# A fused attention, gated MLP and mixture-of-experts kernel: the second product of two expert tiles in halves, with other TensorE work placed between or moved

**Profiler page.** How to read it: one execution, slowest core, us unless ns; L and a number is a source line. 1 busy time by engine, 2 the same in 40 slices (tenths; PEclk the granted TensorE clock), 3 DMA queues, 4 the chain that set the end, 5 groups by cost and what they waited for, 6 DMA issues and landing times.

```text
span 866.8 us, 15264 instructions
## 1 busy us (share of the span) xinstructions
PE 842.8 (97%) x4983; PEld 754.6 (87%) x4984; DVE 385.9 (45%) x735; ACT 298.5 (34%) x694; POOL 217.5 (25%) x196
## 2 busy tenths in 40 slices
PE   6989999999999999999999999999999999999995
PEld 6877899999999999999999999998788888888884
DVE  5878732542263236225422632434224644664351
ACT  5767621322222131212221222335223545453430
POOL 4267899202001100200020001250741111110100
PEclk9999999999999999999999999999999999999999
DMA  6887860010002000200010002206163554655100
GB/s 203 250 305 258 299 240 1 1 50 24 1 1 73 1 1 2 74 1 0 25 49 1 1 37 98 98 25 231 41 251 102 179 216 145 210 191 199 51 18 20
DMA packets 38448, 86.08 MB, mean 99 GB/s; under 512 B 4014, under 2 KB 13230, under 8 KB 38000
## 3 DMA queue, kind: packets, MB, share of 16 engines
q1 hardware_dynamic: 33344, 70.79, 23.9%
q0 software_dynamic: 3360, 10.23, 3.3%
q10 hardware_dynamic: 1680, 4.21, 1.3%
HBM read 71.06 MB, written 14.94 MB: 99 GB/s over the span
## 4 chain that ended last, share of the span: by engine, by line
PE 92%; DMA 2%; DVE 2%; ACT 1%; issue 1%; POOL 1%; SPq 0%; POOLq 0%; ACTq 0%; DVEq 0%
PE ps L955 26%; PE ps L957 26%; PE ps L956 26%; PE ps L900 3%; PE ps L1108 2%; PE ps L920 2%; DMA kt<-kT 1%; PE ps L896 1%; PE ps L1000 1%; PE ps L908 1%; PE ps L1026 1%; DMA xT_rows<-xo 1%; PE ps L997 1%; ACT pr L679 1%; PE ps L1142 0%
## 5 line engine op out<-in xcount | busy, mean ns | idle before, releaser
L955 PE MATMUL ps<-xn_hi,GV_hi 128*128 128x384 f32 x576 | 198.2, 344 | 0.4 <-ACT pr L679 0.4
L957 PE MATMUL ps<-xn_hi,GV_lo 128*128 128x384 f32 x576 | 193.0, 335 | 0.0
L956 PE MATMUL ps<-xn_lo,GV_hi 128*128 128x384 f32 x576 | 192.9, 335 | 0.0
L1264 DVE TENSOR_TENSOR silu<-sig,ps 128x384 f32<-128x384 f32 x72 | 39.9, 554 | 176.3 <-ACT sig L727 175.8
L955 PEld LDWEIGHTS ps<-xn_hi,GV_hi 128*128 128x128 f32 x576 | 108.3, 188 | 2.9 <-ACT pr L679 0.5
L956 PEld LDWEIGHTS ps<-xn_lo,GV_hi 128*128 128x128 f32 x576 | 108.3, 188 | 1.9
L957 PEld LDWEIGHTS ps<-xn_hi,GV_lo 128*128 128x128 f32 x576 | 108.1, 188 | 0.0
L733 ACT ACTIVATE h_hi<-ps 128x384 fp32r<-128x384 f32 x72 | 35.4, 491 | 158.8 <-DVE ps L1269 158.8
L957 PE MATMUL ps<-Wo_hi,h_lo 128*128 128x512 f32 x216 | 85.5, 396 | 0.0
L956 PE MATMUL ps<-Wo_lo,h_hi 128*128 128x512 f32 x216 | 85.3, 395 | 0.0
L955 PE MATMUL ps<-Wo_hi,h_hi 128*128 128x512 f32 x216 | 84.2, 390 | 0.3 <-issue 0.3
(11 more groups left out here) (164 smaller groups left out, 1418.3 us busy)
## 6 DMA issues: line engine op xcount, KB each, us to landing
EW_raw<-w SPq DMA_DIRECT2D x32, 1024.0 KB, 6.0
vt<-vW SPq DMA_DIRECT2D x32, 192.0 KB, 4.4
qraw<-qT SPq DMA_DIRECT2D x16, 288.0 KB, 3.5
kt<-kT SPq DMA_DIRECT2D x16, 288.0 KB, 3.8
xT_rows<-xo SPq DMA_DIRECT2D x16, 288.0 KB, 3.8
xc<-xT_rows SPq DMA_DIRECT2D x6, 768.0 KB, 6.0
y_rows<-ysb SPq DMA_DIRECT2D x6, 768.0 KB, 4.1
vt<-vW SPq DMA_DIRECT2D x16, 128.0 KB, 3.4
```

Of the source, the lines that this page charges most:

```text
L955: nc.tensor.matmul(out, a_hi, b_hi, start=start, stop=False)
L956: nc.tensor.matmul(out, a_hi, b_lo, start=False, stop=False)
L957: return nc.tensor.matmul(out, a_lo, b_hi, start=False, stop=stop)
L1264: nc.vector.tensor_tensor(silu[:], sig[f % 2][:], ps[:, G_BANK + f % 2, 0:CH], ALU.mult).then_inc(silu_ready, 1)
```

**Timings so far.**

- time, three runs: 866.67, 869.9, 870.51 us; median 869.9 us
- the profiled execution: 868.48 us, span 866.8 us
- TensorE matmul busy: 842.8 us, 97% of the span
- TensorE weight load busy: 754.6 us, 87%
- VectorE, ScalarE, GpSimd busy: 385.9, 298.5, 217.5 us
- chain of waits that ended last: 92% TensorE, 2% DMA, 2% VectorE
- mean granted TensorE clock: 0.992
- DMA: 99 GB/s over the span

**Reference program.**

```python
def _moe2_ref(x, w_gate, w1, w2):          # x: 2304 x 512, 8 experts, hidden 1024
    logits = x @ w_gate
    expert_idx = np.argmax(logits, axis=1)
    ...                                    # probs = softmax(logits)
    gate_w = probs[np.arange(N), expert_idx]
    for e in range(E):
        mask = expert_idx == e
        ...
        h = np.maximum(x[mask] @ w1[e], 0.0)
        out[mask] = gate_w[mask, None] * (h @ w2[e])
    return out

def reference(**kwargs):
    attn_out = _attn_ref(**attn_kwargs)    # 4 x 8 heads x 576 x 64, each key window is 64 long
    ...                                    # to 2304 x 512
    x = _moe_ref(x=x, **moe_kwargs)        # rms norm, silu(x @ w_gate) * (x @ w_val) @ w_out, hidden 1536
    return _moe2_ref(x=x, **moe2_kwargs)
```

**Patch.** The second product of a tile now waits for the halves of the transposed hidden rows one by one, and signals `o_half` after its first half; ScalarE may write the first half of `h2T_hi` for the next tile once `o_half` has come, and the second once `o_psum` has. The table of ids stands between the halves of tile 0's second product. For the second to last tile, the last tile's transposes stand between its halves. The table of gates moves from behind tile 2's first product to between tile 1's transposes and tile 2's rows. On VectorE, the low parts of tile 0's hidden rows come ahead of the making of the rows of the id table, the gates are read earlier, and the last tile's low parts stand around the output of the second to last tile.

```diff
--- before.py
+++ after.py
@@ -284,7 +284,7 @@
         rank_ready, table_ready, late_logits = sem("rank_ready"), sem("table_ready"), sem("late_logits")
         head_table, head_rows, head_ids, head_read = sem("head_table"), sem("head_rows"), sem("head_ids"), sem("head_read")
         route_step = sem("route_step")
-        xsT_psum, h_psum, hT_psum, o_psum = sem("xsT_psum"), sem("h_psum"), sem("hT_psum"), sem("o_psum")
+        xsT_psum, h_psum, hT_psum, o_half, o_psum = sem("xsT_psum"), sem("h_psum"), sem("hT_psum"), sem("o_half"), sem("o_psum")
 
         mask_ready, max_ready, rden_ready, p_ready = sem("mask_ready"), sem("max_ready"), sem("rden_ready"), sem("p_ready")
         rrms_ready, xn_ready, silu_ready, h_ready = sem("rrms_ready"), sem("xn_ready"), sem("silu_ready"), sem("h_ready")
@@ -813,7 +813,7 @@
             def hidden_T_hi(s):
                 for j in range(2):
                     act.wait_ge(hT_psum, done(2 * s + j + 1))
-                    act.wait_ge(o_psum, done(s))
+                    act.wait_ge((o_half, o_psum)[j], done(s))
                     nc.scalar.activation(h2T_hi[:, KD * j:KD * (j + 1), :].rearrange("p k t -> p (k t)"),
                                          ps[:, HT_BANK + j, :], ACT.Copy).then_inc(h2T_hi_ready, 1)
 
@@ -877,7 +877,7 @@
 
         @blk.tensor
         def _(pe):
-            for s_ in (s_ready, pt_ready, o_ready, misc_ready, g_ready, v_ready, h_used, xsT_psum, h_psum, hT_psum, o_psum, rank_ready):
+            for s_ in (s_ready, pt_ready, o_ready, misc_ready, g_ready, v_ready, h_used, xsT_psum, h_psum, hT_psum, o_half, o_psum, rank_ready):
                 pe.sem_inc(s_, LEAD)
 
             def mean_squares(c, event):
@@ -1108,16 +1108,19 @@
                         last = nc.tensor.transpose(ps[:, HT_BANK + j, k * P:(k + 1) * P], hrow[:, m * P:(m + 1) * P], ident[:])
                     last.then_inc(hT_psum, 1)
 
-            def second_product(s, e):
-                pe.wait_ge(h2T_ready, done(2 * s + 2))
+            def second_product(s, e, ks=slice(0, KF2)):
                 pe.wait_ge(osb_ready, done(s))
-                for k in range(KF2):
+                for k in range(ks.start, ks.stop):
                     if k % (KF2 // 2) == 0:
+                        pe.wait_ge(h2T_ready, done(2 * s + 1 + k // (KF2 // 2)))
                         pe.wait_ge(w2_split, 2 * e + 1 + k // (KF2 // 2))
                     last = three(ps[:, O2_BANK, :], (h2T_hi[:, k, :], h2T_lo[:, k, :]),
                                  (moving(EW_hi, 1, e, k, slice(0, D)), moving(EW_lo, 1, e, k, slice(0, D))),
                                  k == 0, k == KF2 - 1)
-                last.then_inc(o_psum, 1)
+                    if k == KF2 // 2 - 1:
+                        last.then_inc(o_half, 1)
+                if ks.stop == KF2:
+                    last.then_inc(o_psum, 1)
 
             def last_rows_T(t):
 
@@ -1149,12 +1152,14 @@
                 if left >= 1:
                     then = expert_of(s + 1)
                     first_product(s + 1, (v + 1) % 2, 0, then)
-                hidden_T(s)
-                if left >= 1:
+                    hidden_T(s)
                     first_product(s + 1, (v + 1) % 2, 1, then)
                 if left >= 2:
                     rows_T(s + 2, (v + 2) % DEEP, loads)
-                second_product(s, here)
+                second_product(s, here, slice(0, KF2 // 2))
+                if left == 1:
+                    hidden_T(s + 1)
+                second_product(s, here, slice(KF2 // 2, KF2))
 
             first_product(0, 0, 0, 0)
             for t in range(TPC):
@@ -1166,9 +1171,11 @@
             first_product(1, 1, 0, 0)
             hidden_T(0)
             first_product(1, 1, 1, 0)
+            second_product(0, 0, slice(0, KF2 // 2))
             into_table(TABLE_BANK, row_id[:], 2)
-            second_product(0, 0)
+            second_product(0, 0, slice(KF2 // 2, KF2))
             hidden_T(1)
+            into_table(GATE_BANK, row_gate[:].rearrange("p t i c -> p t (i c)"), 4)
             rows_T(2, 2, 16)
             second_product(1, 0)
             pe.wait_ge(eid_ready, 2)
@@ -1177,7 +1184,6 @@
             first_product(2, 0, 0, e2)
             rows_T(3, 3, 16)
             first_product(2, 0, 1, e2)
-            into_table(GATE_BANK, row_gate[:].rearrange("p t i c -> p t (i c)"), 4)
             for s in range(HEAD, DEEP):
                 slot_tile(s, s, 16 * ((s + 2) // DEEP) + 16)
             with pe.Fori(1, (LEAST - 2) // DEEP) as group:
@@ -1415,6 +1421,14 @@
             chunk(NCH - 1, (NCH - 1) % 2, last=True)
 
 
+            def hidden_T_lo(s, js=range(2)):
+                for j in js:
+                    k = slice(KD * j, KD * (j + 1))
+                    dve.wait_ge(h2T_hi_ready, done(2 * s + j + 1))
+                    v.tensor_tensor(h2T_lo[:, k, :].rearrange("p k t -> p (k t)"), ps[:, HT_BANK + j, :],
+                                    h2T_hi[:, k, :].rearrange("p k t -> p (k t)").bitcast(F32),
+                                    ALU.subtract).then_inc(h2T_ready, 1)
+
             for t in sums:
                 link(v.memset(t[:, 0:EPAD], 0.0))
             dve.wait_ge(late_logits, TPC)
@@ -1441,18 +1455,11 @@
             link(v.tensor_reduce(start_of[:], started[:], AX.X, ALU.add))
             link(v.scalar_tensor_tensor(out=tile_at[:], in0=start_of[:], scalar=float(P), in1=tile_in[:],
                                         op0=ALU.mult, op1=ALU.add))
+            hidden_T_lo(0)
             link(v.tensor_tensor(in_tile[:], per_token(tile_at[:], COLS),
                                  slot_edge[:, HEAD:HEAD + COLS].unsqueeze(1).to_broadcast([P, TT, COLS]), ALU.is_equal))
             v.tensor_tensor(row_id[:], in_tile[:], per_token(tok_id1[:], COLS), ALU.mult).then_inc(rows_ready, 1)
             make_pick(slice(EARLY, TT), rows_ready)
-
-            def hidden_T_lo(s):
-                for j in range(2):
-                    k = slice(KD * j, KD * (j + 1))
-                    dve.wait_ge(h2T_hi_ready, done(2 * s + j + 1))
-                    v.tensor_tensor(h2T_lo[:, k, :].rearrange("p k t -> p (k t)"), ps[:, HT_BANK + j, :],
-                                    h2T_hi[:, k, :].rearrange("p k t -> p (k t)").bitcast(F32),
-                                    ALU.subtract).then_inc(h2T_ready, 1)
 
             def rows_out(s, u, stored):
                 dve.wait_ge(o_psum, done(s + 1))
@@ -1461,7 +1468,6 @@
                 v.tensor_scalar(osb[u][:], ps[:, O2_BANK, :], slot_gate[:, bass.ds(s, 1)], None,
                                 ALU.mult).then_inc(osb_ready, 1)
 
-            hidden_T_lo(0)
             link(v.tensor_tensor(ended[:], start[:, 1:E + 1].unsqueeze(1).to_broadcast([P, SLOTS, E]),
                                  tile_no[:].unsqueeze(2).to_broadcast([P, SLOTS, E]), ALU.is_le))
             link(v.tensor_reduce(eid_f[:], ended[:], AX.X, ALU.add))
@@ -1481,6 +1487,8 @@
             v.tensor_copy(first[:], any_at[:]).then_inc(eid_ready, 1)
             rows_out(0, 0, None)
             hidden_T_lo(1)
+            dve.wait_ge(table_ready, 2)
+            gates_of(slice(HEAD, SLOTS), ps[:, GATE_BANK, 0:SLOTS - HEAD], ps[:, GATE_BANK, COLS:COLS + SLOTS - HEAD])
             rows_lo(2, 0)
             rows_out(1, 1, None)
             rows_lo(3, 1)
@@ -1505,19 +1513,22 @@
                     next_ = expert_at(s + 1)
                 if left >= 2:
                     after_next = expert_at(s + 2)
-                hidden_T_lo(s)
+                if left >= 1:
+                    hidden_T_lo(s)
                 if left >= 2:
                     subtract_for(after_next, 0, (0,))
                     rows_lo(s + 2, v4 % 2)
                     subtract_for(after_next, 0, (1,))
                 if left >= 1:
                     subtract_for(next_, 1, (2, 3))
+                if left == 1:
+                    hidden_T_lo(s + 1, (0,))
                 rows_out(s, v4, stored)
+                if left == 1:
+                    hidden_T_lo(s + 1, (1,))
 
             used = used_tiles(dve)
             subtract_for(expert_at(3), 0, (0, 1))
-            dve.wait_ge(table_ready, 2)
-            gates_of(slice(HEAD, SLOTS), ps[:, GATE_BANK, 0:SLOTS - HEAD], ps[:, GATE_BANK, COLS:COLS + SLOTS - HEAD])
             for s in range(HEAD, DEEP):
                 slot_tile(s, s, None)
             with dve.Fori(1, (LEAST - 2) // DEEP) as group:
```

**Predicted.** The prediction took the kernel as bound by TensorE over the experts, so only idle places and a clock dip could be won: 0.8 + 1.5 + 0.6 = 2.9 us off 869.9 us gives 867.0 us, range 863.8 to 869.9 us.

**Effect.** About level: a run takes 0.48% less time than it did.

The changed kernel took 863.84 us (median of 10 runs, 860.92 to 866.75), the kernel before 868.04 us in its 10 runs beside it: a ratio of 0.9952 with a 95% interval of [0.9932, 0.9971], 4.2 us less. In a second comparison the same change gave 863.92 against 867.59 us, a ratio of 0.9964 [0.9948, 0.9979]. A ratio and its interval are worked out from all runs, and the ratio can differ by up to 0.001 from the quotient of the two medians.

The account below looks back on a forecast made before the run.

Parts of the forecast that it names:

- the starting number: Time of the kernel before, 869.9 us, from which the forecast took off 2.9 us to reach 867.0 us.
- The likeliest case of the forecast: Whole kernel: time within 0.5% of before, chance 0.79; faster by over 0.5% had 0.17, slower by over 0.5% 0.04.
- The clock: Behind the id table, 605 to 610 us: a dip to 0.66 costs about 1.7 us; a third counted, 0.6 us.
- The idle times at the head: Idle of 0.15 us ahead of the id table and 1.14 us ahead of tile 1's second product go; with restarts 1.5 us.
- The last tile: Gap between the last two tiles' products: 3.10 us less 1.49 us still waited and 0.85 us, about 0.8 us gained.
- In the loop the waits per half free nothing: Tile loop: waiting for each half gains nothing, as nothing is waited for there.
- The rival that did not come: Id table ends 2.5 us later: late gathers, 2 us waiting, two 1.7 us dips, about 873 us; slower by over 0.5%: 0.04.

**Why the prediction was right, and which term was too small.**

The forecast was 867.0 us, 2.9 us less, within a range of 863.8 to 869.9 us; the time was 863.84 us, 4.2 us less, at the range's lower edge. In a second comparison the gain was 3.7 us. Direction and places were right, one term was much too small. Of the 3.2 us between 867.0 and 863.84 us only 1.3 us are the gain. The other 1.9 us are the starting number, 869.9 us as the median of three runs where ten gave 868.04 us. The likeliest case of the forecast, a change within 0.5%, came with little room (0.48%).

The main cause of the measured gain lies at the head of the expert stage, not at the last tile. From tile 0's transposes to tile 2's, TensorE took 28.58 us instead of 32.03 us, 3.45 us less: about 1.6 us by a dip of its clock that is gone, the rest by idle times that are filled. From the second to last tile's transposes to the last matmul it took 16.55 us instead of 17.27 us, 0.72 us less.

- **The clock, forecast 0.6 us, measured about 1.6 us.** Before the change the granted clock was 0.75 from 604 to 609 us and 0.91 from 609 to 614 us, right behind the id table: 5 x 0.25 + 5 x 0.09 = 1.7 us of matmul work lost, and the 24 matmuls of tile 0's second product took 7.16 us where both halves take 5.58 us after the change. The prediction had the price of the dip right and counted a third of it, because the dip "may only move". It went altogether: after, the clock is 1.00 in the whole stretch, in both traces of the change.
- **The place of the id table is what removed the dip.** With the table between the halves of tile 0's product and the gate table left where it was, the head became 1.71 us shorter than with the waits per half alone, and the clock stayed at 1.00. With the gate table moved and the id table left, the clock fell to 0.66 as before. With all of the change but the id table put ahead of the product again, it fell to 0.66; that kernel took 869.43 us against 867.72 us before, part of it by 1.33 us of idle time ahead of the table. All five traces with one table ahead of the product have the dip, all six with one table between the halves have none. All executions together say the same, with a somewhat smaller gain: the mean clock over the span was 0.9932 in 88 runs of the kernel before and 0.9945 in 63 runs of kernels with the table between the halves. An estimate from these two numbers is 0.0013 x 866 us = 1.1 us (0.6 to 1.6 us by the spread of the runs).
- **Why that place keeps the clock up is not shown.** The move doubled the wide matmuls between tile 0's transposes and the table, 12 to 24, but halved those between the table and tile 1's transposes, 24 to 12. It also closed a pause of about 0.3 us just ahead of the table, and no run separates the two. Nor is it narrow work in a row as such: after the change transposes, gate table and transposes follow one another for 3.2 us (610.05 to 613.26 us) at a clock of 1.00. And 4 us of narrow work near 590 us, the same in every kernel here, had a dip behind them in 2 of 13 traces.
- **What can lower it.** With the id table computed twice in a row, TensorE had no idle time in the profile, yet the clock fell to 0.82 and then 0.50 (1.2 GHz), and the head was 5.16 us longer, 3.2 us beyond the 1.93 us of the second chain. So 36 narrow matmuls (26 columns each) lowered the clock without idle time. The Trainium skill, "TensorE: Matmul & The Clock Gate", section "What's actually happening", says that the throttled clock is the default and that activity of the engine releases it; the trace agrees in that the clock rose again behind wide matmuls, and adds that it fell here with no idle time before it.
- **The idle times at the head, forecast 1.5 us, measured 3.45 - 1.6 = about 1.9 us.** The idle of 1.14 us ahead of tile 1's second product and the 0.15 us ahead of the id table are gone; the rest are short pauses and slower first matmuls around them. The prediction gave the 1.14 us to the moved gate table. That is enough by itself (with the gate table alone moved the head was 1.45 us shorter), but half of it would have gone without: with the waits per half alone the idle was 0.59 us.
- **The last tile, forecast 0.8 us, measured 0.72 us.** The gap between the two products became 1.49 us, to the hundredth what the prediction added up from the wait for the scaling, the scaling and the hand-over. It also took off 0.85 us for the transposes in the stream without saying from where; they took 0.79 us and a first matmul behind them that is 0.09 us slower. The cause of the gain was given only in part: 0.5 us come from waiting for the first half of the transposed rows alone, and the transposes moved in between add only 0.22 us, since the product then waits for the output bank.
- **"In the loop the waits per half free nothing": right.** The middle stretch, 209.06 us before, was 208.65 and 209.32 us with the change and 209.91 us with the waits per half alone. But "in the loop" is not "nowhere": head and last together were 1.09 us shorter with these waits alone, and such a kernel took 865.8 us against 867.2 us.
- **The rival that did not come: gathers too late, and a longer dip.** The id table did end later, and the gather was issued at 607.84 instead of 605.91 us. It takes about 3.6 us to land (3.3 to 3.8 us in the trace), so 611.4 us, and tile 2's rows are transposed at 612.85 us: 1.4 us to spare, made by the gate table that now stands ahead. Without the gate table there, TensorE waited 0.16 us for the rows. The longer dip behind transposes, gate table and transposes did not come in any of the five traces that have this row and the single table between the halves. With the id table behind the whole product the rival came true, in another form: VectorE's rows for the gate table came 1.98 us late, the clock fell to 0.56 and 0.50 for 10 us, and the kernel took 870.32 us against 867.72 us.

**What to carry to other kernels.**

A narrow chain of matmuls (a routing table, transposes, logits) can cost more than its own time, since TensorE's clock can fall behind it: one dip cost 1.6 us, and here it went when the chain was placed between two halves of a wide product. It does not fall behind every such chain, nor in every execution, so try the place, and read the granted clock by short windows and in more than one execution: one dip (3.4 us at half clock) changes the mean over this span by only 0.002, as much as dips that come and go elsewhere. Where a product waits for operands made in two halves, wait per half: it cost nothing in the stream without gaps and gave 0.5 to 0.55 us at each gap. And when a gap is filled, ask what is waited for next: here it was the one output bank, and a free bank for the last tile gave another 1.39 us in the trace.

**What the runs showed that was not expected.**

Where TensorE leaves the tile loop for the unrolled last tiles, an idle time appears that waits for nothing the profile shows, and it differs between executions of one kernel. Timelines of the kernel with the waits per half alone, of the one with the id table alone moved, and of the whole change in its second run:

```profile
814.71 0.49 PE L955 MATMUL ps<-EW_hi,xsT_hi 128*128 x1 [0.98 <-issue]
```

```profile
811.39 0.49 PE L955 MATMUL ps<-EW_hi,xsT_hi 128*128 x1 [1.50 <-issue]
```

```profile
810.23 0.49 PE L955 MATMUL ps<-EW_hi,xsT_hi 128*128 x1 [0.38 <-issue]
```

In the first trace of the change none is shown. The middle stretches differ by it: each is longer than the 208.65 us of the one without idle time by this idle time plus 0.27 to 0.31 us, which the start after a gap costs (with 1.50 us it took 210.43 us, with 0.38 us 209.32 us). It hides a part of what a change of a microsecond gives. The Trainium skill, "Runtime: NRT & Kernel Launch", section "Instruction fetch mechanics", says that a taken branch whose target lies outside the instructions at hand has to wait for them to be fetched. No run here tests whether that is the cause, and why it varies between 0 and 1.50 us stays open.
